# Exponential of the next tile ahead of the copy, and a pair's loads in steps 4 to 8

## The edit

ScalarE issues v of a pair in step 4 (both heads together), qA, qB, kA and kB in steps 5 to 8, where it issued vA to kB in steps 1 to 6; the first pair keeps its own order. In a step, ScalarE now does the exponential of tile t + 1 ahead of the copy of tile t's transposes; in the last step of a pair the copy still comes first, and the exponential of the next pair's tile 0 follows it. The copies of the output and the normalising of the halves come ahead of that exponential. The engines' other programs are the same.

```diff
-            LOADS_AT = {1: "vA", 2: "vB", 3: "qA", 4: "qB", 5: "kA", 6: "kB"}
+            LOADS_AT = {4: "v", 5: "qA", 6: "qB", 7: "kA", 8: "kB"}
             FIRST_LOADS_AT = {0: "next k", 2: "v", 5: "qA", 6: "qB", 8: "k"}
...
                     for t in range(NQT):
-                        softmax(i, p, t, first)
                         if t in COPY_AT and not first:
                             copy_out(i - 1, COPY_AT[t])
                         if t == 0 and not first and not (isinstance(i, int) and i == 1):
                             normalise_halves(i - 2)
+                        if t < MID:
+                            softmax(i, p, t + 1, first)
                         copy_probs(i, t, first)
+                        if t == MID and not last:
+                            softmax(i + 1, 1 - p, 0, False)
                         if t == 0 and not first:
                             guard_sums(i - 1, 1 - p)
...
+                softmax(0, 0, 0, True)
                 each_pair(act, pair)
```

## What the kernel has to compute

```python
factor, scale = 2, 1.0 / np.sqrt(D)                       # B, H, S, D = 4, 8, 1152, 64
q_pool = q.reshape(B, H, S // factor, factor, D).mean(axis=3)
scores = scale * np.matmul(q_pool, k.transpose(0, 1, 3, 2))
scores = scores - np.max(scores, axis=-1, keepdims=True)
attn = np.exp(scores)
attn = attn / (np.sum(attn, axis=-1, keepdims=True) + 1e-09)
x = np.matmul(attn, v)               # then heads side by side: x is (B, 576, 512)
...
h = x.transpose(0, 2, 1) @ U @ V     # rank 32
u = x + h.transpose(0, 2, 1)
out = u + np.maximum(u @ w_ch1, 0.0) @ w_ch2              # 512 -> 2048 -> 512
```

## The kernel as it stood

| what | value |
|---|---|
| time, median of 3 runs | 897.7 us (895.18 to 897.9) |
| the profiled execution's own time | 893.62 us |
| its span in the trace | 891.8 us |
| TensorE busy | 861.2 us (97%) |
| VectorE busy | 436.8 us (49%) |
| ScalarE busy | 360.1 us (40%) |
| attention, 150 to 260 us: TensorE / VectorE / ScalarE busy | 108.8 / 85.5 / 72.5 us of 110 |
| the same: share of the DMA engines, granted TensorE clock | 0.87, 1.00 |
| one pair (201.1 to 227.6 us): TensorE / VectorE / ScalarE busy | 26.2 / 20.7 / 17.5 us of 26.5 |

### Its profile

One profiled execution on the slowest core, in us unless ns is written; L12 is line 12 of the kernel. 1 busy time (PEld: TensorE's weight loads), 2 busy tenths in 40 slices (PEclk: granted clock), 3 DMA queues, 4 the chain that ended last, 5 costly groups with the idle time before them and its releaser, 6 DMA issues. The chain is left out here.

```text
span 891.8 us, 15630 instructions
## 1 busy us (share of the span) xinstructions
PE 861.2 (97%) x5888; PEld 678.8 (76%) x5888; DVE 436.8 (49%) x496; ACT 360.1 (40%) x671; POOL 297.0 (33%) x208
## 2 busy tenths in 40 slices
PE   4789999999999999999999999999999999999998
PEld 3566666766666766666657999999999999899997
DVE  5867877777877777878516213212212212212111
ACT  4656666666666666666414421111111111111110
POOL 3675775555775555770037520000000000000000
PEclk9999999999999999999999999999999999999999
DMA  5898888898888898985658000000000000001001
GB/s 203 221 240 223 221 221 210 239 257 219 230 210 223 233 252 226 228 218 136 154 169 285 1 1 36 1 1 36 1 1 35 0 0 35 0 0 35 1 0 36
DMA packets 47746, 112.31 MB, mean 126 GB/s; under 512 B 10336, under 2 KB 14432, under 8 KB 47712
## 3 DMA queue, kind: packets, MB, share of 16 engines
q1 hardware_dynamic: 34464, 73.30, 30.9%
q10 hardware_dynamic: 13248, 38.54, 15.8%
HBM read 50.46 MB, written 4.72 MB: 62 GB/s over the span
## 5 line engine op out<-in xcount | busy, mean ns | idle before, releaser
L540 DVE TENSOR_REDUCE neg_max<-trio 128x1 f32<-128x1152 f32 x144 | 194.3, 1349 | 70.5 <-PE trio L310 70.2
L854 DVE SCALAR_TENSOR_TENSOR hT<-trio,hT 128x384 fp32r<-128x384 f32 x96 | 53.6, 558 | 274.4 <-ACT hT L798 274.4
L431 ACT ACTIVATE probs<-trio,neg_max 128x1152 f32<-128x1152 f32 x144 | 175.4, 1218 | 20.3 <-DVE stage L550 12.4
L711 PE MATMUL trio<-w_hi,hT 128*128 128x512 f32 x576 | 179.1, 392 | 0.0
L798 ACT ACTIVATE hT<-trio 128x384 fp32r<-128x384 f32 x96 | 47.2, 491 | 306.3 <-PE trio L700 306.3
L349 PE MATMUL solo<-pT,v_keysA 128*64 128x256 f32 x576 | 160.9, 391 | 2.7 <-DMA pT<-stage 2.7
L349 PE MATMUL solo<-pT,v_keysB 128*64 128x256 f32 x576 | 160.9, 391 | 0.0
L550 DVE STREAM_TRANSPOSE stage<-probs 128x768 f32<-128x768 f32 x144 | 139.3, 968 | 25.1 <-DMA pT<-stage 24.9
L700 PE MATMUL trio<-uT_hi,w_hi 128*128 128x384 f32 x384 | 131.0, 341 | 0.0
L700 PE MATMUL trio<-uT_lo,w_hi 128*128 128x384 f32 x384 | 129.4, 337 | 0.0
L700 PE MATMUL trio<-uT_hi,w_lo 128*128 128x384 f32 x384 | 128.8, 335 | 0.0
(11 more groups left out here) (84 smaller groups left out, 1301.9 us busy)
## 6 DMA issues: line engine op xcount, KB each, us to landing
pT<-stage SPq DMA_DIRECT2D x256, 120.0 KB, 3.3
pT<-stage SPq DMA_DIRECT2D x256, 96.0 KB, 5.1
w_raw<-in_moe_w_ch_dram SPq DMA_DIRECT2D x16, 512.0 KB, 9.7
q_rawA<-in_q_dram ACTq DMA_DIRECT2D x14, 576.0 KB, 6.3
q_rawB<-in_q_dram ACTq DMA_DIRECT2D x14, 576.0 KB, 7.2
k_rawA<-in_k_dram ACTq DMA_DIRECT2D x16, 384.0 KB, 7.3
k_rawB<-in_k_dram ACTq DMA_DIRECT2D x16, 384.0 KB, 7.2
v_keysA<-in_v_dram ACTq DMA_DIRECT2D x16, 288.0 KB, 3.8
```

Of the source, the lines that this page charges most:

```text
L431: nc.scalar.activation(probs[(p + t) % 2][:, :].rearrange("p (c n) -> p c n", c=3), score_banks(p, t), ACT.Exp, bias=neg_max[:, t:t + 1], ...
L540: nc.vector.tensor_reduce(neg_max[:, t:t + 1], score_banks(p, t), XY, ALU.max, negate=True).then_inc(max_ready, 1)
L711: mm = pe.matmul(ps_acc[:, n, :], hT[:, a, f % 2, n * P:(n + 1) * P], w2[b][:, f, :], start=(f == 0 and e == 0), stop=(f == NF - 1 and e = ...
L854: nc.vector.scalar_tensor_tensor(out=hT[:, 1, f % 2, :], in0=ps_h[:, f % 2, 0:C3], scalar=0.0, in1=hT[:, 0, f % 2, :].bitcast(F32), op0=AL ...
```

## A guess before measuring

In attention, TensorE, the DMA engines and a ScalarE-TensorE round run close to full, the round pacing the lighter steps. Gaining 0.6 to 0.8 us a pair over 15 pairs, 9 to 12 us, gives 887 us, range 872 to 898.

## Timing with the edit

Faster: a run takes 0.6% less time than it did.

The changed kernel takes 889.98 us (median of 11 runs, 887.15 to 893.92) against 896.5 us (11 runs of the kernel before, 893.44 to 898.55): a ratio of 0.994 with a 95% interval of 0.9917 to 0.9962. The profiled execution took 887.15 us, its span is 885.3 us, 6.5 us less than before.

The account below looks back on a forecast made before the run.

Parts of the forecast that it names:

- the steady pairs: Attention stage: 0.6 to 0.8 us gained a pair, over 15 pairs 9 to 12 us.
- VectorE's wait for the move: At step 4, VectorE waited 1.43 us for the late half's move; beside a busy TensorE, so worth little.
- the light steps: Lighter steps of a pair, paced by the round: to fall from 2.63 to 2.5 us.
- TensorE's own pace: Lighter steps: TensorE by itself would take 2.15 us a step, which the change would not reach.
- a round of exponential, transposes, copy and exponential: Lighter steps, between ScalarE and TensorE: turns once in 2.63 us and sets the pace; the change takes the transposes out.
- a new round: Over two lighter steps, transposes, maximum, exponential, sum and copy: together 4.9 us, about 2.5 a step with handovers.
- The idle time ahead of the transposes: Before the transposes' weight loads on TensorE: 36.4 us, about 2.3 us a pair, as the round's cost.
- the next limit: Late half's move, awaited by VectorE at step 4: would limit the shorter steps had the loads stayed in steps 1 to 3.
- The step after a pair's first: There the exponential now runs during the values; the step gains about 0.5 us.
- The feared cost: Copies behind a waiting exponential cost TensorE 0.3 us in two filled steps, 0.6 us a pair: 907 us; slower 0.15.

## Review

### Why the prediction was right on the time and half wrong on the reason

The forecast was 887 us with a range of 872 to 898, and faster. The kernel became faster, by 0.6% (889.98 us against 896.5). The gain has two causes of about equal size in the traces, and the prediction had one of them at over twice its size and called the other worth little. That the time came within 3 us of the forecast is in part luck: the steady pairs, forecast to give 9 to 12 us, gave 3.9, and a stall that the forecast did not count gave 4.0 more.

**The first cause, about 4 us: one stall in the second of the 16 pairs.** In the kernel before, the loads of that pair share the DMA engines with the move of the late half of the first pair. The move lands late, TensorE waits 2.1 us for it, and its granted clock then falls to 0.50. The pair takes 30.25 us, and 26.21 after the change. With the loads of this pair alone put later, everything else as before, the kernel took 892.68 us against 896.0, a ratio of 0.9961. In three of the profiles the first pair takes the same 24.5 us, so the waits of VectorE in the second can be compared: 4.06 us in the kernel before, 3.65 with the old order and the loads of v at the start of step 4, 0.79 with the whole change. The prediction said that VectorE's wait for the move lies beside a busy TensorE and is worth little. That step holds for a steady pair, from which it was read (1.43 us of wait on VectorE, none on TensorE), and fails for the second pair, where the wait was 4.06 us and reached TensorE. The list of the longest single waits would have shown it.

**The second cause, 0.30 us a pair, 3.9 us over 13 pairs: the light steps, the first three of a pair's nine, fall to TensorE's own pace.** The prediction said that a round of exponential, transposes, copy and exponential limits these steps to 2.63 us, that TensorE alone would need 2.15, and that a new round would allow 2.5; it made 0.6 to 0.8 us a pair of it. The step that failed is the reading of TensorE's idle time, and with it TensorE's own pace, for which it gave no row. That pace is 2.56 to 2.57 us. In the changed kernel TensorE begins the transposes 0.39 us after the copy has ended, and nothing releases it; and with the old order, too, the steps from 1 to 2 and from 2 to 3 take 2.56 us once no load stands in them. The idle time ahead of the transposes, 36.4 us of it put down to the exponential, was read as a wait. But 0.38 to 0.39 us of each gap of 0.45 to 0.55 us is there when TensorE waits for nothing, and it is still there after the change (46.2 us in all before, 43.1 after). Only 0.06 to 0.14 us a step was a wait. The round by itself was no limit: in the first pair of the kernel before, which has no values to compute, two steps without a load take 2.33 us each. The new round, put at 4.9 us over two steps, is no limit either, since two steps of TensorE take 5.1.

**What held the light steps back stood on ScalarE between a copy and the next exponential.** With the loads moved out of steps 1 and 2 and the old order kept, the steps after them fell from 2.70 and 2.63 to 2.56 us. The Trainium skill, page "DMA: Bandwidth & Descriptors", section "Issuing engines are not separate DMA queues", calls the time to initiate a DMA usually small relative to the DMA itself. The trace agrees on the size, 0.34 to 0.51 us an issue in a steady pair, against 3.6 us and more to landing, but here that time stood in a chain and counted. The issue alone does not explain it all: in the last two pairs of the kernel before the same loads of v in steps 1 and 2 delay the next exponential by only 0.1 us, against 0.3 to 0.4 in the steady pairs, and the steps stay at 2.56 to 2.57 us. Those two pairs are written out and the steady ones run in a loop; that this is the reason is not shown. The step from a pair's first to its second has no load: it takes 2.65 us in each kernel with the old order and 2.56 to 2.57 with the new, which takes an instruction on the row sums out of the way from the copy to the exponential. So 0.07 of the 0.30 us are the order's own.

**Neither edit gave the gain alone, and the prediction priced only the order.** With the loads alone moved to steps 4 to 8 the kernel took 900.19 us against 896.0 (ratio 1.0049): two issues at step 4 push the next exponential back by about 1 us, the step grows by half a microsecond, and a pair takes 27.22 us. With the order alone it took 895.8 us (ratio 0.9988, an interval that holds 1): in its profile the light steps fall to 2.57 us and a pair takes 26.45. The prediction said that the move of the late half would become the next limit had the loads stayed. That is right in kind and small: VectorE waits 27.5 us for it in all, against 24.9 before, and two of the 13 steady pairs lose 0.6 to 0.8 us by it. Most of what the order alone lacks must then lie outside these pairs, and its profile, with a first pair of 30.3 us against 24.5, can't tell where. Together a pair takes 26.32 us. What the new order gives the loads is a place for the issue behind an exponential that has already run. With the old order and the loads of steps 4 to 8 issued in ScalarE's wait for the transposes, the kernel took 891.87 us (ratio 0.9963), its steps from 5 on as short as with the whole change.

**The rest.** The step after a pair's first gained 0.07 us (2.64 to 2.57) and not 0.5: the rest of it was TensorE's own. The feared cost, copies that hold up TensorE by 0.3 us in two of the heavier steps, did not come: none of the steps from 4 on grew by more than 0.03 us. Of 8.0 us won in the attention stage, 1.5 were lost after it.

### What to carry to other kernels

A gap put down to a wait is a wait only as far as it exceeds the gap that the same instruction has when nothing releases it: compare with a step, or a stage, in which the supposed cause is absent. Issuing a transfer can cost its engine time in program order (0.1 to 0.4 us for one here), so put the issue where that engine waits anyway, and away from the stretch in which a transfer that someone waits for is still under way. Look at the longest single wait, not only at the typical one: one pair in 16 held half of this gain.

### What was unexpected of the hardware

TensorE's rate early on differs from one profile to the next, and moves more than the change does. In the first pair the changed kernel's profile has the matmul of scores (64x384) at 0.33 us from 19 us on, that of the order alone at 0.52 us up to 37 us, and these first pairs take 24.49 and 30.3 us. In the profile of the change with the second pair's loads early, the records show the lower level, 1.2 GHz, outright (the granted clock stands ahead of the DMA share and GB/s):

```profile
25.00:30.00 5.00, 4.46 (x22) 3.22 (x21) 3.06 (x4) 2.66 (x6) 4.76 (x5) 0.50 0.49 118
```

The profile of the order alone has 1.00 in that column with the matmul at 0.52 us, the length that it has at 0.50 in the kernel before (near 58 us). So the length of a known matmul is the safer sign. The Trainium skill, page "TensorE: Matmul & The Clock Gate", section "What's actually happening", ties the lower level to a TensorE that has been idle; the second pair of the kernel before agrees in kind, where 0.50 follows an idle stretch of 2.1 us.

After the last pair the granted clock fell to 0.50 for a while, about 0.66 on the mean of 5 us or more, in four profiles, the whole change, the order alone, the issue after the exponential, and the second pair's loads early, and stayed at 1.00 in the three others. In the changed kernel and in the kernel before:

```profile
432.00:437.00 5.00, 5.00 (x20) 2.75 (x20) 0.21 (x1) 0.83 (x3) 0.00 (x0) 0.67 0.68 155
```

```profile
440.00:445.00 5.00, 5.00 (x32) 2.66 (x34) 0.21 (x1) 0.83 (x3) 0.00 (x0) 1.00 0.62 139
```

That is the 1.5 us lost after the attention stage: from the last transposes to the end it takes 454.6 to 456.2 us in the four profiles and 453.1 to 453.5 in the three others. What sets it off was not tried, and idle time alone does not tell the two apart: in the 4 us before, TensorE was busy for 2.2 us in the changed kernel and in the kernel before.
